# Expert tiles turned by VectorE in 32x32 squares that DMAs carry to place

## What was changed

A 32x32 transpose on VectorE turns each square in place, but does not move squares between partition groups. h is turned this way out of PSUM into `h32`, then 16 transfers from SBUF to SBUF (8 issued by SyncE, 8 by ScalarE) carry squares from partition group i to group j of `hraw`. ScalarE takes the relu as it writes the leading part, VectorE makes the remaining part in eight operations of one chunk. Gathered tiles 2 to 42 are turned by VectorE before they are stored to `xsort`, and the fetch (four transfers of 32 partitions, from SyncE) puts the squares in place; tiles 0 and 1 are still turned by TensorE. VectorE does the turning of gathered tiles within the first 6 steps, eight a step. The gather buffers are 8, and the buffers of the last stage have room of their own.

```diff
-GB = 4
+GB = 8
+G32 = 4
+SQ = 32
+NQ = P // SQ
+BY_PE = 2
+PER_STEP = 8
...
+        def slot32(n):
+            return (n - BY_PE) % G32
+        def turned_by(t):
+            return min(MT, BY_PE + PER_STEP * (t + 1))
+        STEPS = 1 + next(t for t in range(MT) if turned_by(t) == MT)
+        def move_squares(eng, part, landed):
+            for j in range(2 * part, 2 * part + 2):
+                for i in range(NQ):
+                    eng.dma_start(hraw[SQ * j:SQ * (j + 1), (F // NQ) * i:(F // NQ) * (i + 1)],
+                                  h32[SQ * i:SQ * (i + 1), (F // NQ) * j:(F // NQ) * (j + 1)]).then_inc(landed, 16)
...
@@ SyncE @@
+            def put(n):
+                sp.wait_ge(m_gturned, n - BY_PE + 1)
+                sp.dma_start(xsort[n * P:(n + 1) * P, :], g32[slot32(n)]).then_inc(xs_out[slot32(n)], 16)
+            def fetch(t):
+                sp.wait_ge(m_xlo, t)
+                for j in range(NQ):
+                    sp.dma_start(xraw[SQ * j:SQ * (j + 1)].rearrange("a (i x) -> a i x", i=NQ),
+                                 xsort[bass.ds(t * P, P), P * j:P * (j + 1)].rearrange("(i a) x -> a i x", i=NQ)).then_inc(xg_in, 16)
+            def expert_step(t):
+                sp.wait_ge(m_hturned, 2 * t + 2)
+                move_squares(sp, 0, ht_in[0])
+            for t in range(STEPS):
+                done = turned_by(t - 1) if t else BY_PE
+                for n in range(done, min(done + 4, MT)):
+                    put(n)
+                expert_step(t)
+                for n in range(done + 4, turned_by(t)):
+                    put(n)
+                if t + 2 < MT:
+                    sp.wait_ge(xs_out[slot32(t + 2)], 16 * ((t + 2 - BY_PE) // G32 + 1))
+                    fetch(t + 2)
...
@@ TensorE @@
-            def layer2(t, half, slot, first=False):
-                if half == 0 and not first:
+            def layer2(t, slot, first=False):
+                if not first:
                     pe.wait_ge(m_ycopied, t)
...
             def expert_step(t, last=False):
                 layer1(t)
...
-                layer2(t - 1, 0, slot, first=isinstance(t, int) and t == 1)
-                turn_h(t, 0)
-                if not last:
-                    turn_x(t + 1)
-                layer2(t - 1, 1, slot)
-                turn_h(t, 1)
+                layer2(t - 1, slot, first=isinstance(t, int) and t == 1)
...
@@ VectorE @@
+            def turn_gathered(n):
+                dve.wait_ge(g_in[n % GB], 16 * (n // GB + 1))
+                if n >= BY_PE + G32:
+                    dve.wait_ge(xs_out[slot32(n)], 16 * ((n - BY_PE) // G32))
+                nc.vector.transpose(g32[slot32(n)].rearrange("p (j c b) -> p c j b", j=NQ, c=DC),
+                                    gath[n % GB][:, 16:16 + D].rearrange("p (c j b) -> p c j b", j=NQ, c=DC)).then_inc(m_gturned, 1)
+            def turn_h(t, j):
+                dve.wait_ge(m_h, 2 * t + j + 1)
+                nc.vector.transpose(h32.rearrange("p (q c b) -> p c q b", q=NQ, c=HC)[:, 4 * j:4 * j + 4],
+                                    bank[j][:].rearrange("p (c q b) -> p c q b", c=4, q=NQ)).then_inc(m_hturned, 1)
...
+                some(2)
+                turn_h(t, 0)
+                some(2)
+                turn_h(t, 1)
+                if not last:
+                    rest_x(t + 1, by_pe=isinstance(t, int) and t + 1 < BY_PE)
+                some(2)
                 rest_h(t, 0)
...
                 rest_h(t, 1)
+                some(2)
...
@@ ScalarE @@
+                if not last:
+                    lead_x(t + 1, by_pe=first)
+                act.wait_ge(m_hturned, 2 * t + 2)
+                move_squares(act, 1, ht_in[1])
                 if not first:
                     store_y(t - 1)
+                lead_h(t, 0)
                 lead_h(t, 1)
...
@@ GpSimd @@
-                if t >= GB:
-                    pool.wait_ge(xs_out[u], 16 * (t // GB))
+                elif t >= GB:
+                    pool.wait_ge(m_gturned, t - GB - BY_PE + 1)
```

More of the change, by code:

```diff
@@ L122, in build @@
         early.close()
-        REST = GB * ROW + 4 * GN + GT * D + 2 * D
-        rest = sb("rest", [P, REST])
+        REST = GB * ROW + G32 * D + 2 * D + 2 * F
+        middle = ExitStack()
+        rest = middle.enter_context(nc.sbuf_tensor("rest", [P, REST], F32))
+        xt = middle.enter_context(nc.sbuf_tensor("xt", [P, 2 * D], F32R))
+        hid = middle.enter_context(nc.sbuf_tensor("hid", [P, 2 * F], F32R))
+        middle.close()
+        xT = xt[:, :].rearrange("p (s c i) -> p s c i", s=2, c=DC)
+        hT = hid[:, :].rearrange("p (s c i) -> p s c i", s=2, c=HC)
+        SHARED = GB * ROW + G32 * D + D
+        shared = sb("shared", [P, SHARED])
         xin = sb("xin", [P, 2, DC, GN], F32R)
[L128 to L131, removed]
+        hbs = sb("hbs", [P, 4 * GN], F32R)
+        hb = hbs[:, :].rearrange("p (b s n) -> p b s n", b=2, s=2)
         at = [0]
@@ L143, in later, with last @@
             return rest[:, a:a + n]
+        def last(n):
+            a = at[0]
+            at[0] += n
+            return shared[:, a:a + n]
         q_sb = [part(HEADS * QT).rearrange("p (s a i) -> p s a i", s=2, a=PAIRS) for _ in range(2)]
@@ L174, in build @@
         gath = [later(ROW) for _ in range(GB)]
-        xg = later(D)
-        h_sb = later(F)
+        g32 = [later(D) for _ in range(G32)]
         y_sb = later(D)
+        xraw = later(D)
+        h32 = later(F)
+        hraw = later(F)
         assert at[0] <= REST, at[0]
[L181 to L189, removed]
+        at[0] = 0
+        ya = [last(D) for _ in range(GT)]
+        yb = [last(D) for _ in range(GT)]
+        out_sb = [last(D) for _ in range(GT)]
+        sg = [last(GN) for _ in range(2)]
+        h2 = [last(GN) for _ in range(2)]
+        assert at[0] <= GB * ROW + G32 * D, at[0]
         tcmp = cand_room[0:1, 0:MT * (E - 1)].rearrange("p (t e) -> p t e", t=MT)
@@ L258, in build @@
         g_in = [sem(f"g_in{i}") for i in range(GB)]
-        xs_out = [sem(f"xs_out{i}") for i in range(GB)]
+        m_gturned = sem("m_gturned")
+        xs_out = [sem(f"xs_out{i}") for i in range(G32)]
         xg_in = sem("xg_in")
@@ L264, in build @@
         m_h = sem("m_h")
-        m_relu = sem("m_relu")
         m_hturned = sem("m_hturned")
+        ht_in = [sem(f"ht_in{i}") for i in range(2)]
         m_hhi = sem("m_hhi")
@@ L386, in _ @@
             load_logits(slice(early_tt, TT))
[L389 to L397, removed]
+            def put(n):
[19 more added lines that the diff above has]
+                    fetch(t + 2)
+            for u in range(G32):
+                sp.wait_ge(xs_out[u], 16 * ((MT - BY_PE - 1 - u) // G32 + 1))
+            with sp.Fori(STEPS, MT - 2) as t:
+                expert_step(t)
+                fetch(t + 2)
+            expert_step(MT - 2)
+            expert_step(MT - 1)
             with sp.Fori(0, GROUPS) as n:
@@ L478, in _ @@
             ps_y, ps_x = bank[2], bank[3]
-            ps_ht = wide[0]
             def split3(dst, lhs, c, w_hi_at, w_lo_at, first, last):
@@ L488, in wslice, with turn_x @@
                 return wts[:, bass.ds(a, 512)]
[L490 to L497, removed]
+            def turn_x(t):
+                rows = gath[t][:, 16:16 + D]
+                pe.wait_ge(g_in[t], 16)
+                if t:
                     pe.wait_ge(m_xlo, t)
@@ L500, in turn_x @@
                     mm = pe.transpose(ps_x[:, c * P:(c + 1) * P], rows[:, c * P:(c + 1) * P], ident)
-                    if first and c == 0:
+                    if t == 0 and c == 0:
                         mm.then_inc(m_y, 1)
@@ L511, in layer1 @@
                 for j in range(2):
+                    if first and j:
+                        turn_x(1)
                     if not first:
-                        pe.wait_ge(m_relu, 2 * t - 1 + j)
+                        pe.wait_ge(m_hturned, 2 * t - 1 + j)
                     for c in range(DC):
@@ L517, in layer1 @@
                     mm.then_inc(m_h, 1)
-            def layer2(t, half, slot, first=False):
-                if half == 0 and not first:
+            def layer2(t, slot, first=False):
+                if not first:
                     pe.wait_ge(m_ycopied, t)
[L522 to L538, removed]
+                for half in range(2):
+                    pe.wait_ge(m_hlo, 2 * t + half + 1)
+                    for c in range(4 * half, 4 * half + 4):
+                        a = slot * (2 * EW) + (ROOM + D * F // P + c * D)
+                        mm = split3(ps_y[:], hT, c, wslice(a), wslice(a + EW), c == 0, c == HC - 1)
@@ L539, in expert_step @@
+                mm.then_inc(m_y, 1)
+            def expert_step(t):
                 layer1(t)
                 slot = pe.value_load(tile_slot[0:1, bass.ds(t - 1, 1)], min_val=0, max_val=1)
-                layer2(t - 1, 0, slot, first=isinstance(t, int) and t == 1)
-                turn_h(t, 0)
-                if not last:
```

(105 more changed lines are left out.)

## The computation

```python
N, D, E, F = (2304, 512, 8, 1024)          # tokens, width, experts, hidden width
logits = x @ w_gate
noisy_logits = logits + np.log1p(np.exp(x @ w_noise)) * noise
top2 = np.argpartition(-noisy_logits, 2, axis=1)[:, :2]
...
for e in range(E):
    for k in range(2):
        mask = top2[:, k] == e
        h = np.maximum(x[mask] @ w1[e], 0.0)
        out[mask] += top2_w[mask, k, None] * (h @ w2[e])
```

## Where the time went without the edit

| | |
|---|---|
| time, median of 3 runs | 1205.48 us (1201.16 to 1205.67) |
| span of the profiled execution | 1202.9 us |
| busy share PE / DVE / ACT / POOL | 95% / 34% / 24% / 40% |
| chain that ended last, by engine | PE 80%, DMA 8%, POOL 4%, issue 3% |
| expert matmuls, 512 columns | 2064, of 395 to 412 ns each, overlapping |
| DMA engines busy, 180 to 270 us (three slices) | 8, 8, 8 tenths |
| `xsort` stores and fetches, `ysort` stores | 43, 42, 43 of 256 KB |

### Profiler output for the unedited kernel

How to read it: one execution, slowest core, us unless ns; L and a number is a source line. 1 busy time by engine, 2 the same in 40 slices (tenths; PEclk the granted TensorE clock), 3 DMA queues, 4 the chain that set the end, 5 groups by cost and what they waited for, 6 DMA issues and landing times.

```text
span 1202.9 us, 19407 instructions
## 1 busy us (share of the span) xinstructions
PE 1139.0 (95%) x6316; PEld 1002.6 (83%) x6317; DVE 412.6 (34%) x703; ACT 293.3 (24%) x675; POOL 483.7 (40%) x335
## 2 busy tenths in 40 slices
PE   7999439997899999999999998999999999999998
PEld 7999437886688888888888887999999999999997
DVE  6677452222122222222222224342232333323322
ACT  5777401121111111111112112221121121211211
POOL 5883054458483838392967517710010010100000
PEclk9999669999899999999999999999999999999999
DMA  8998338884242424332333322301020020200000
GB/s 251 285 314 274 64 111 280 271 261 131 70 142 81 135 79 126 100 124 94 131 122 121 106 79 77 98 27 53 1 79 0 0 78 0 78 0 0 27 1 27
DMA packets 62637, 129.26 MB, mean 107 GB/s; under 512 B 12784, under 2 KB 20976, under 8 KB 62608
## 3 DMA queue, kind: packets, MB, share of 16 engines
q0 software_dynamic: 18128, 64.42, 18.2%
q1 hardware_dynamic: 32240, 42.17, 10.8%
q10 hardware_dynamic: 12240, 22.29, 5.4%
HBM read 94.21 MB, written 34.64 MB: 107 GB/s over the span
## 4 chain that ended last, share of the span: by engine, by line
PE 80%; DMA 8%; POOL 4%; issue 3%; SPq 2%; DVE 2%; ACT 1%; POOLq 0%; ACTq 0%; DVEq 0%
PE bank L483 11%; PE bank L485 11%; PE bank L484 10%; PE bank L587 4%; PE bank L589 4%; PE bank L588 4%; PE wide L587 4%; PE wide L589 4%; PE wide L588 4%; PE bank L419 3%; PE wide L605 3%; DMA rest<-xrows,ids 3%; PE wide L606 3%; PE wide L607 3%; DMA xsort<-rest 3%
## 5 line engine op out<-in xcount | busy, mean ns | idle before, releaser
L1007 POOL TENSOR_TENSOR wts<-stage,cfs 128x1024 fp32r<-128x1024 f32 x82 | 156.1, 1904 | 129.7 <-PE bank L485 119.6
L1009 POOL TENSOR_TENSOR wts<-stage,wts 128x1024 fp32r<-128x1024 f32 x82 | 196.6, 2398 | 6.4
L483 PE MATMUL bank<-wts,xin 128*128 x344 | 141.7, 412 | 13.7 <-POOL wts L1009 10.5
L779 DVE TENSOR_TENSOR hid<-wide,hid 128x512 fp32r<-128x512 f32 x86 | 59.5, 691 | 266.9 <-ACT hid L911 254.1
L483 PE MATMUL bank<-wts,hid 128*128 x344 | 140.3, 408 | 0.3 <-ACT rest L920 0.3
L911 ACT CAST hid<-wide 128x512 fp32r<-128x512 f32 x86 | 50.5, 587 | 363.7 <-PE wide L534 323.0
L485 PE MATMUL bank<-wts,xin 128*128 x344 | 137.8, 401 | 0.0
L484 PE MATMUL bank<-wts,xin 128*128 x344 | 137.8, 401 | 0.0
L485 PE MATMUL bank<-wts,hid 128*128 x344 | 136.6, 397 | 0.0
L484 PE MATMUL bank<-wts,hid 128*128 x344 | 135.8, 395 | 0.0
L1084 POOL DMA_INDIRECT rest<-ysort,posi x36 | 34.4, 955 | 249.8 <-PE bank L570 240.1
(11 more groups left out here) (126 smaller groups left out, 1935.9 us busy)
## 6 DMA issues: line engine op xcount, KB each, us to landing
stage<-wexp POOLq DMA_DIRECT2D x64, 512.0 KB, 4.0
xsort<-rest SPq DMA_DIRECT2D x43, 256.0 KB
ysort<-rest ACTq DMA_DIRECT2D x43, 256.0 KB
rest<-xsort ACTq DMA_DIRECT2D x42, 256.0 KB
stage<-wffn POOLq DMA_DIRECT2D x18, 512.0 KB, 3.8
arena<-vt SPq DMA_DIRECT2D x24, 260.0 KB, 4.1
arena<-kt SPq DMA_DIRECT2D x24, 256.0 KB, 3.8
arena<-qt SPq DMA_DIRECT2D x48, 96.0 KB, 4.3
```

Source lines behind the costliest of these rows:

```text
L483: pe.matmul(dst, lhs[:, 0, c, :], w_hi_at, start=first, stop=False)
L779: nc.vector.tensor_tensor(hT[:, 1, cs, :], wide[0][:, half, :].rearrange("p (c i) -> p c i", c=4), hT[:, 0, cs, :].bitcast(F32), ALU.subtr ...
L1007: nc.gpsimd.tensor_tensor(hi, stage[u][:], cvec(K_ONE, 1).to_broadcast([P, CH]), ALU.mult).then_inc(w_hi, 1)
L1009: nc.gpsimd.tensor_tensor(lo, stage[u][:], hi.bitcast(F32), ALU.subtract).then_inc(w_lo, 1)
```

## Forecast, written ahead of the run

TensorE was taken to bound the expert stage; 33 later steps gaining 1.05 us each give 35 us, less 10 us for the late eleventh step and about 4 us for unfilled waits: 21 us gained, 1184 us, range 1156 to 1224.

## Measured

The edit cost 8.5% of the run time.

The changed kernel takes 1307.57 us (median of 4 runs, 1303.74 to 1310.75) beside 1205.49 us of the kernel before: the ratio is 1.0845, 95% interval 1.0806 to 1.0883. It is 102 us slower, where 1184 us were forecast.

The account below looks back on a forecast made before the run.

Parts of the forecast that it names:

- the matmuls without transposes take 11.25 us a step: TensorE, expert stage: with all twelve transposes gone, 48 matmuls at about 0.234 us take 11.25 us if they never wait.
- The sum of h's way to the second layer, 10.6 us: Between the layers: transpose 0.7, issue 4.1, landing 4.3 and passes 1.5 us give about 10.6 us, just fitting 11.25 us.
- 4.7 forecast: Carrying h's squares: eight transfers on each of two queues, about 0.59 us each, take 4.7 us to issue.
- 4.3 forecast: Landing of h's squares: 4.3 us after issue, taken from a 96 KB load.
- 0.7 forecast: VectorE's square transpose of h, ahead of the transfers: an estimated 0.7 us.
- 1.5 us had been put down for both passes behind the transfers: ScalarE's and VectorE's passes over h after the transfers, before the second layer: an estimated 1.5 us together.
- Two tiles are in flight, half of what is late reaches the period: Expert stage: only half of h's lateness lengthens a step, so 11.5 us a step, 1.05 us gained.
- the forecast's bad case of 13.4 us a step and 1240 us: Strongest other way: squares land late every step, h arrives 15.5 us after the first layer; no chance of its own given.
- The first six steps were forecast at 16 us each: Steps beside the gathers: VectorE's in-order list and squares on full DMA engines make each an estimated 16 us.
- the eleventh at a lag of 10 us: After the gathers: the eleventh step starts about 10 us later than before, taken off the 35 us gain.
- about 4 us had been put down for the unfilled waits at the first and the last tile together: First and last tile: unfilled waits cost about 4 us of the gain.
- the old weight wait: TensorE's wait for the next expert's weights, until 305.18 us before the change, was to swallow some early lateness; no size given.

## Afterwards

### Why the prediction was wrong

**The main cause.** h's way to the second layer became one serial loop per tile that is longer than the matmuls: VectorE makes h's remaining part of one tile, turns the squares of the next, sixteen transfers are issued and land, ScalarE takes the relu, and VectorE begins again. Two things add up in it: the carry of the squares (the sixteen transfers), and stalls of VectorE, whose operations with two SBUF inputs stand still while GpSimd splits weights. From tile 9 to tile 39 a step took 14.67 us on the mean, 12.56 us in the kernel before, and the 48 matmuls of a step need 11.25 us. Taking one of the two away, the other or both gave:

```
                                    squares carried    not carried
remaining part from two SBUF inputs      1307.6           1181.5 us
remaining part from PSUM                 1226.2           1160.9 us
```

The kernel before took 1205.5 us. The kernels without the transfers leave the blocks of h in the wrong places; the work of TensorE and VectorE is the same. Without the transfers alone, 126 us go; without the stalls alone, 81 us; without both, 147 us. So the rest of the change was worth 45 us, and the loop took these and 102 us more. The two share 126 + 81 - 147 = 60 us, since either is partly hidden under 11.25 us of matmuls once the other is gone. The carry is the larger: with it alone the kernel is slower than before, with the stalls alone it is faster (ratio 0.9813).

**That the matmuls without transposes take 11.25 us a step** was right. With neither carry nor stall most steps after the gathers are 11.2 us (a few 12.0), against 12.56 us before.

**The sum of h's way to the second layer, 10.6 us, had its transfers nearly right and its VectorE term wrong.** Issuing eight transfers took 5.3 us on ScalarE's queue (4.7 forecast), and after the gathers the last landed 2 to 4.6 us after its issue began (4.3 forecast). With GpSimd idle the whole loop took 10.39 us, though the turning took 1.25 us (0.7 forecast) and ScalarE's copy and store of y, 1.45 us, were not in the sum. What failed is the end of the sum: 1.5 us had been put down for both passes behind the transfers, ScalarE's relu and VectorE's remaining part. VectorE's pass alone takes 1.71 us with GpSimd idle and mostly 6 to 10 us while GpSimd splits weights. The stall was not in the forecast at all. In the kernel before, the same subtraction read h from PSUM and took 681 to 693 ns in all 86 instances with as much splitting going on. With the changed kernel's operations both inputs lie in SBUF, and single ones last up to 2527 ns, close to the 2.49 us of a whole operation of GpSimd, while those beside no splitting stay at 293 ns or less. With h's subtraction put back on a PSUM input it takes 690 to 693 ns again, though in the same kernel the remaining part of x, still made from two SBUF inputs, takes up to 2406 ns. With GpSimd's splitting cut to 8 of 1024 columns, which leaves most of the weights unconverted, and VectorE's code unchanged, the group's busy time halved (187.7 to 94.6 us) and the kernel took 1240.2 us.

The Trainium skill says this in SBUF — State Buffer, section "SBUF: two separate sides": VectorE and GpSimd share a pair of ports, a VectorE operation with two SBUF inputs takes it against a GpSimd operation that reads SBUF, and the one that comes second waits for the whole of the other. The 2527 ns beside 283 ns for the median agree with waiting out a whole operation; GpSimd lost little on its side (2398 ns on the mean before, 2469 ns after).

**"Two tiles are in flight, half of what is late reaches the period"** failed, and it was the step of reasoning that made the forecast mild. VectorE turns h of tile t only after it has finished h of tile t-1, as they follow each other in its in-order list and h has one buffer. So the period is at least the length of the whole loop: 16.50 us from one start to the next with eight operations that stalls stretched to 7.84 us, 10.39 us with 1.71 us for them, and 13.55 us without stalls of h where squares landed late beside a weight load. What a slow loop takes over 11.25 us counts in full, and a fast one at 10.4 us wins back less than 1 us. The same halving is in the forecast's bad case of 13.4 us a step and 1240 us, which had transfers landing late in every step as its cause and was still too good.

**The first six steps were forecast at 16 us each and the eleventh at a lag of 10 us.** Lag is how much later than before ScalarE copies y of a tile. It was 14.4 us at tile 0, where about 4 us had been put down for the unfilled waits at the first and the last tile together. Three steps of 21 to 22 us and one of 15.2 us brought it to 43.9 us at tile 4. The end of the old weight wait swallowed part of it, as forecast, and 38.6 us were left at tile 9, whose y is copied in the eleventh step. The carry is most of this as well: without it there was no lag at tile 0 and 8.2 us at tile 4. Beside the gathers the last square landed 4.9 to 6.0 us after its issue began. The order of SyncE's work was the smaller part: with x fetched ahead of the step's second four stores the kernel took 1299.7 us, 8 us less.

**What stays open.** The first steps still take 14 to 15 us without the carry, with the DMA engines 94% busy (84 to 90% in the kernel before, with steps of 12.6 us). Whether the full engines or the stores that VectorE waits for set that was not separated. Nor was it tried to take the loop apart, with a second buffer for h and VectorE turning the next tile's h before it finishes the last one's.

### What to carry to other kernels

Work moved off the busiest engine is free only if the loop it joins stays shorter than what is left on that engine: follow the dependence from one iteration to the next through each in-order engine and single buffer, and add up all of it, the time to issue every transfer included. Before counting an operation at its old duration, compare where its operands lie: here a VectorE subtraction that read PSUM and then read SBUF twice went from a steady 0.69 us a half to 6 to 10 us a tile beside GpSimd. And when two delays sit in one loop, measure each alone and both together: here they were worth 126 and 81 us alone, and 147 us together.

### What the hardware showed beyond that

- In the changed kernel eight transfers of 32 KB cost ScalarE's queue 5.3 us and SyncE's 5.0 us in nearly every step after the gathers, 0.62 to 0.66 us each; among the gathers SyncE's took up to 6.5 us. A 96 KB load cost SyncE 0.59 us, and the 256 KB store of y cost ScalarE 0.39 us. At these sizes the number of transfers is the price, not the bytes.
- Counted from the start of its own issue, the last of them landed after 1.95 us with no weight load under way (at 287.28 us), after up to 4.6 us beside one, and after 4.9 to 6.0 us among the gathers.
- TensorE paid for some waits twice. In the changed kernel, after 2.9 us without work from 611.8 us on, seven of its next matmuls were 0.43 us apart and not 0.23 us. The granted clock between 616 and 618 us was 0.50, the lower of its two levels (1.2 and not 2.4 GHz), after 1.00 up to 615 us: 1.4 us on top. Over the whole run it was 0.936 in the changed kernel, 0.974 in the one before and 0.977 without the carry.
